# Scaling and negating the score maxima on ScalarE instead of VectorE in a local-attention kernel

**Profile.** How to read it: one execution, slowest core, us unless ns; L and a number is a source line. 1 busy time by engine, 2 the same in 40 slices (tenths; PEclk the granted TensorE clock), 3 DMA queues, 4 the chain that set the end, 5 groups by cost and what they waited for, 6 DMA issues and landing times.

```text
span 980.2 us, 16903 instructions
## 1 busy us (share of the span) xinstructions
PE 956.6 (98%) x6200; PEld 922.1 (94%) x6200; DVE 747.5 (76%) x1257; ACT 340.9 (35%) x861; POOL 313.5 (32%) x280
## 2 busy tenths in 40 slices
PE   7999789999999999999999999999999999999998
PEld 4777679999999999999999999999999999999998
DVE  6999967767767777677677688788787787777776
ACT  5899764444422122122121343343121221111111
POOL 6333846999600300001100577986003000000000
PEclk7999879999999999999999999999999999999999
DMA  7467447877797555676555587776875555765552
GB/s 277 145 214 254 151 155 269 321 285 281 292 361 268 219 206 194 257 252 234 221 218 204 208 323 276 296 279 234 342 265 194 194 197 208 271 235 216 195 194 86
DMA packets 43991, 232.57 MB, mean 237 GB/s; under 512 B 4752, under 2 KB 5008, under 8 KB 34704
## 3 DMA queue, kind: packets, MB, share of 16 engines
q1 hardware_dynamic: 43920, 231.63, 63.5%
HBM read 160.83 MB, written 70.78 MB: 236 GB/s over the span
## 4 chain that ended last, share of the span: by engine, by line
PE 89%; DVE 5%; DMA 2%; ACT 1%; POOL 1%; issue 1%; SPq 0%; DVEq 0%; POOLq 0%; ACTq 0%
PE ps L1072 17%; PE ps L1073 17%; PE ps L1074 17%; PE ps L1081 10%; PE ps L1082 10%; PE ps L1083 10%; DVE p_loc L723 2%; PE ps L945 1%; DMA a_kept<-a_mat 1%; PE ps L908 1%; DVE top L688 1%; PE ps L975 1%; PE ps L902 1%; ACT p_loc L534 1%; PE ps L1008 1%
## 5 line engine op out<-in xcount | busy, mean ns | idle before, releaser
L1072 PE MATMUL ps<-b_mat,a_mat 128*128 128x384 f32 x1008 | 338.2, 336 | 2.7 <-issue 1.6
L1073 PE MATMUL ps<-b_mat,a_mat 128*128 128x384 f32 x1008 | 337.5, 335 | 0.0
L1074 PE MATMUL ps<-b_mat,a_mat 128*128 128x384 f32 x1008 | 337.5, 335 | 0.0
L669 ACT ACTIVATE ps<-gate 128x768 f32<-128x768 f32 x72 | 58.8, 816 | 401.6 <-DVE gate L847 401.6
L1072 PEld LDWEIGHTS ps<-b_mat,a_mat 128*128 128x128 f32 x1008 | 189.7, 188 | 4.5 <-issue 2.8
L1081 PE MATMUL ps<-h_mat,o_mat 128*128 128x384 f32 x576 | 192.8, 335 | 0.3 <-DVE h_mat L792 0.2
L1083 PE MATMUL ps<-h_mat,o_mat 128*128 128x384 f32 x576 | 192.5, 334 | 0.0
L1082 PE MATMUL ps<-h_mat,o_mat 128*128 128x384 f32 x576 | 192.4, 334 | 0.0
L1073 PEld LDWEIGHTS ps<-b_mat,a_mat 128*128 128x128 f32 x1008 | 189.8, 188 | 0.0
L1074 PEld LDWEIGHTS ps<-b_mat,a_mat 128*128 128x128 f32 x1008 | 189.8, 188 | 0.0
L808 DVE TENSOR_TENSOR y_sum<-ps,y_sum 128x384 f32<-128x384 f32 x240 | 132.8, 554 | 65.1 <-PE ps L1083 65.1
(11 more groups left out here) (90 smaller groups left out, 1160.0 us busy)
## 6 DMA issues: line engine op xcount, KB each, us to landing
a_mat<-a_kept SPq DMA_DIRECT2D x48, 1792.0 KB, 7.3
a_kept<-a_mat SPq DMA_DIRECT2D x24, 1792.0 KB, 7.7
o_mat<-o_kept SPq DMA_DIRECT2D x48, 512.0 KB, 7.5
a_raw<-in_w_in SPq DMA_DIRECT2D x24, 512.0 KB, 3.6
o_kept<-o_mat SPq DMA_DIRECT2D x24, 512.0 KB, 3.8
qk_in<-in_qk_t SPq DMA_DIRECT2D x16, 576.0 KB, 5.0
x_raw<-activations SPq DMA_DIRECT2D x6, 1536.0 KB, 10.6
o_raw<-in_w_out SPq DMA_DIRECT2D x24, 256.0 KB, 2.9
```

The source lines that it names most:

```text
L669: nc.scalar.activation(both, gate[:], ACT.Sigmoid).then_inc(sig_done, 1)
L1072: nc.tensor.matmul(dst, w[:, 0, :], x[:, 0, :], start=(c == 0), stop=False)
L1073: nc.tensor.matmul(dst, w[:, 0, :], x[:, 1, :], start=False, stop=False)
L1074: last = nc.tensor.matmul(dst, w[:, 1, :], x[:, 0, :], start=False, stop=(c == 1))
```

**Timings so far.**

| | us |
|---|---|
| median of 3 runs | 979.59 (977.45 to 980.38) |
| profiled execution, time / span | 981.97 / 980.2 |
| TensorE busy | 956.6 (98%) |
| VectorE busy | 747.5 (76%) |
| ScalarE busy | 340.9 (35%) |
| GpSimd busy | 313.5 (32%) |

**Task.**

```python
def sm_attn(qq, kk, vv):                       # on q, k, v averaged over 4 neighbours
    s = scale * np.matmul(qq, kk.transpose(0, 1, 3, 2))
    s = s - np.max(s, axis=-1, keepdims=True)
    a = np.exp(s)
    a = a / (np.sum(a, axis=-1, keepdims=True) + 1e-09)
    return np.matmul(a, vv)
out_up = np.repeat(sm_attn(q_d, k_d, v_d), 4, axis=2)

mask = np.abs(pos[:, None] - pos[None, :]) < 4 # local branch, on the full q, k, v
scores = np.where(mask, scale * np.matmul(q, k.transpose(0, 1, 3, 2)), -1000000000.0)
scores = scores - np.max(scores, axis=-1, keepdims=True)
attn = np.exp(scores)
attn = attn / (np.sum(attn, axis=-1, keepdims=True) + 1e-09)
x = out_up + np.matmul(attn, v)                # 4 batches, 8 heads, 576 tokens, 64 per head
...
y = ((sigmoid(x @ w_gate) * (x @ w_val)) @ w_out)   # 2304 x 512, d_ff 1536
z = ((silu(y @ w_gate2) * (y @ w_val2)) @ w_out2)
```

**Patch.** VectorE's two multiplications a unit (`negate`) and their table `neg_scale` are dropped. ScalarE computes the same bias with a scaled copy: one instruction ahead of the full exponentials, two ahead of the rest exponentials (the local and the pooled scale differ), and waits for them. VectorE, ahead of taking maxima, now waits until ScalarE has read the maxima that stood in the same buffer two units before.

```diff
--- before.py
+++ after.py
@@ -154,7 +154,6 @@
             total = ab("total", [QB, 2, ROWS])
             total_eps = ab("total_eps", [QB, 2, ROWS])
             inv = ab("inv", [QB, 2, ROWS])
-            neg_scale = ab("neg_scale", [QB, ROWS])
             repeats = ab("repeats", [QB, ROWS])
             pooled_out = ab("pooled_out", [P, SD])
             x_out = ab("x_out", [P, 2, SEQ])
@@ -526,6 +525,8 @@
         def _(act_e):
             def exps_full(u, par):
 
+                act_e.wait_ge(maxed, 2 * u + 1)
+                nc.scalar.activation(bias[:, par, 0:LA], top[:, par, 0:LA], ACT.Copy, scale=-SCALE).then_inc(biased, 1)
                 act_e.wait_ge(biased, 2 * u + 1)
                 for head in range(2):
                     s = full_scores(head).rearrange("p (g k) -> p g k", k=KB)
@@ -538,6 +539,10 @@
 
             def exps_rest(u, par):
 
+                act_e.wait_ge(maxed, 2 * u + 2)
+                nc.scalar.activation(bias[:, par, LA:LG], top[:, par, LA:LG], ACT.Copy, scale=-SCALE)
+                nc.scalar.activation(bias[0:QT, par, LG:ROWS], top[0:QT, par, LG:ROWS], ACT.Copy,
+                                     scale=-POOL_SCALE).then_inc(biased, 1)
                 act_e.wait_ge(biased, 2 * u + 2)
                 for head in range(2):
                     n = local_group(head, FULL)
@@ -684,6 +689,8 @@
             def top_full(u, par):
 
                 dve.wait_ge(scored, 2 * u + 1)
+                if not isinstance(u, int) or u > 1:
+                    dve.wait_ge(biased, 2 * u - 3)
                 s = ps[0:QB, SCORE_BANK[0][0]:SCORE_BANK[0][1] + 1, 0:FULL * KB].rearrange("p a (g k) -> p a g k", k=KB)
                 nc.vector.tensor_reduce(top[:, par, 0:LA].rearrange("p (a g) -> p a g", g=FULL), s,
                                         AX.X, ALU.max).then_inc(maxed, 1)
@@ -691,6 +698,8 @@
             def top_rest(u, par):
 
                 dve.wait_ge(scored, 2 * u + 2)
+                if not isinstance(u, int) or u > 1:
+                    dve.wait_ge(biased, 2 * u - 2)
                 banks = slice(SCORE_BANK[1][0], SCORE_BANK[1][1] + 1)
                 nc.vector.tensor_reduce(top[:, par, LA:LG], ps[0:QB, banks, LAST_COL:LAST_COL + KB], AX.X, ALU.max)
                 s = ps[0:QT, banks, POOL_COL:POOL_COL + 2 * SD].rearrange("p a (g k) -> p a g k", k=SD)
@@ -699,13 +708,6 @@
 
             def columns(rest):
                 return slice(LA, ROWS) if rest else slice(0, LA)
-
-            def negate(u, rest, par):
-
-                dve.wait_ge(maxed, 2 * u + (2 if rest else 1))
-                cols = columns(rest)
-                nc.vector.tensor_tensor(bias[:, par, cols], top[:, par, cols], neg_scale[:, cols],
-                                        ALU.mult).then_inc(biased, 1)
 
             def add_eps(u, par):
 
@@ -760,7 +762,6 @@
                 n, pn = u + 1, 1 - par
                 if after:
                     top_full(n, pn)
-                    negate(n, False, pn)
                 add_eps(u, par)
                 invert(u, par)
                 norm_local(u, 0, FULL, par)
@@ -769,7 +770,6 @@
                 norm_pooled(u, par)
                 if after:
                     top_rest(n, pn)
-                    negate(n, True, pn)
                 if before:
                     copy_pooled(u - 1)
                     combine(u - 1, h - 1 + par, pn)
@@ -861,8 +861,6 @@
             nc.vector.memset(zeros[:], 0.0).then_inc(warm_zero, 1)
             nc.vector.memset(top[:], 0.0)
             nc.vector.memset(total[:], 1.0)
-            nc.vector.memset(neg_scale[:, 0:LG], -SCALE)
-            nc.vector.memset(neg_scale[:, LG:], -POOL_SCALE)
             nc.vector.memset(repeats[:, 0:LG], 1.0)
             nc.vector.memset(repeats[:, LG:], float(POOLED)).then_inc(rows_set, 1)
             dve.wait_ge(rows_set, 1)
@@ -874,9 +872,7 @@
             dve.wait_ge(first_step, 2)
             nc.vector.tensor_tensor(qk_sum[:, 0], qk_sum[:, 0], four[:, :, :, 3], ALU.add).then_inc(first_pooled, 1)
             top_full(0, 0)
-            negate(0, False, 0)
             top_rest(0, 0)
-            negate(0, True, 0)
             unit(0, 0, 0, before=False)
             unit(1, 0, 1)
             unit(2, 1, 0)
```

**Effect.** The kernel needs nearly the same time, 0.23% more.

The change made the kernel slower: 982.67 us (median of 20 runs, 979.04 to 986.05) against 979.69 us (20 runs, 976.33 to 981.99), a ratio of 1.0023 with a 95% interval of 1.0012 to 1.0034 (the two medians alone differ by 0.30%). Of the 20 runs of the change, 15 had a mean granted clock of TensorE of 0.981 to 0.984 and a median of 982.79 us, the other 5 had 0.988 to 0.991 and a median of 979.74 us. The ratios in this document leave out one run of 988.76 us, of the kernel with the rest maxima alone on ScalarE, which was more than 1.5% above the fastest run of its kernel. The profiled execution of the kernel after took 984.41 us, its span is 981.7 us; VectorE's busy time went from 747.5 to 738.9 us, ScalarE's from 340.9 to 347.8 us.

What follows compares the result with a forecast made beforehand. From 45 to 89 us three engines are nearly full and ScalarE's path lengthens units; later VectorE ends last. Terms: 1 to 2 us more, 2.5 to 4 less, about 0.4 less; sum 1 to 2 less, 978.2 us (974.5 to 982.5).

Steps and rivals of the forecast that it cites:

- The even units, from 45 to 89 us: Attention, 45 to 89 us: the copies lengthen a unit by 0.1 to 0.3 us, 1 to 2 us over eight units.
- The path: ScalarE, from copying rest transposes to the end of the full exponentials: the full-maxima copy there adds 0.25 to 0.3 us.
- The longer unit: Attention, 45 to 89 us: each unit 0.1 to 0.3 us longer, with VectorE's 0.2 us given back in part.
- the sorting of the copies: Units from 45 to 89 us: full copy (0.25 to 0.3 us) costs; rest copies (about 0.35 us) vanish in idle time.
- The relief in the later units: Attention, 89 to 143 us: VectorE ends last; its rest-maxima multiplication took 0.85 instead of 0.17 us while GpSimd worked.
- The step that failed: Attention, 89 to 143 us: ScalarE has room, 0.5 to 0.8 us less in each of five units, 2.5 to 4 us.
- The 0.4 us put down for the start: Start of the attention: about 0.4 us less.
- The other side: All units: copies cost 0.6 to 0.7 us each, ScalarE sets the pace, TensorE's clock falls more: 983.5 us; slower, chance 0.21.

**Why the prediction was wrong.**

The prediction was 978.2 us (974.5 to 982.5), a little faster; the kernel took 982.67 us, 0.23% slower (1.0012 to 1.0034). The main cause, as far as the runs show it, is the two copies that ScalarE now makes ahead of the rest exponentials in the later units. They put 0.3 us into ScalarE's order where it has no gap (in the kernel before it was busy for 8.00 of 8 us there). VectorE's addition to the softmax sums then falls 0.2 us behind the start of a GpSimd operation instead of 0.1 us ahead of it and takes 0.56 instead of 0.20 us; TensorE waits 0.88 instead of 0.19 us ahead of the transposes, its granted clock falls to the lower level, and that one unit, number 12 of 0 to 15, takes 11.34 instead of 9.07 us. Of nine traces the five with these copies in unit 11 show 10.7 to 11.7 us there and a granted clock of 0.50 to 0.54, the four without them 8.4 to 9.1 us and 1.00. Over all runs with a recorded clock, kernels with these copies had a mean granted clock of 0.986 or less in 36 of 68, kernels without them in 9 of 100; and of the change's own 20 runs the 15 at the lower clock took 982.79 us (median), the other five 979.74 us, which is the time of the kernel before (979.69 us).

- **The even units, from 45 to 89 us.** The prediction said that the copy ahead of the full exponentials lies on the path, that the two ahead of the rest vanish in 0.5 us of idle time, and that a unit gets 0.1 to 0.3 us longer. The path held: of the seven full scores from unit 5 to unit 11, five waited for ScalarE in one trace of the change and all seven in the other, against one before. The longer unit did not show: 7.33 and 7.22 us in the two traces of the change, 7.28 us before. Nor did the sorting of the copies: with the full maxima alone on ScalarE a unit took 7.19 us, with the rest maxima alone 7.43 us, the reverse of it. With VectorE's multiplications taken away and nothing put on ScalarE it took 7.08 us, so the relief is some 0.2 us, which the prediction gave back only in part. Each of these is one trace, and two traces of the same kernel differ by 0.1 us, so none of these differences is more than a hint.
- **The relief in the later units.** The prediction saw that VectorE's multiplications cost more there, beside GpSimd's work. That was right: without any negation the whole kernel was 4 to 5 us faster (ratio 0.9955, 0.9938 to 0.9972), and in the traces the stretch behind unit 11's scores was 4.2 us shorter. That this is near the 2.5 to 4 us forecast is in part luck: the forecast was the gain after paying for the copies, and the clock, which it left out, was also higher in that stretch (0.86 against 0.78 between 107 and 143 us).
- **The step that failed** is the gain of 2.5 to 4 us in the later units, by which ScalarE has room there and its 0.35 us of copies in place of a wait for VectorE leave 0.5 to 0.8 us less in each of five units. The size was read from one wait of 1.21 us and from five such waits in the whole trace, 5.6 us in all; but only three of them, 3.4 us, lie behind 89 us, and of the five multiplications of rest maxima there two were slow (0.85 and 0.81 us), the others took 0.17 us. The 0.4 us put down for the start can't be seen: unit 5 began at 45.00 and 44.18 us in the two traces of the change, at 44.82 us before. And ScalarE had no room where it counted. When the splits of the feed-forward activations begin, it was busy for 8.00 of 8 us even in the kernel before (95.48 to 103.48 us), and it is on the way to VectorE: the sums can't be inverted before the rest exponentials end. In place of the 3.4 us that ScalarE waited for VectorE, VectorE waited 5.3 us for the rest exponentials behind 89 us, against 1.7 us before. With only the rest maxima on ScalarE the kernel took 980.76 us (ratio 1.0014, 0.9993 to 1.0036), not the 977 to 978.5 us of this step; with only the full maxima 978.77 us (0.9989, 0.9970 to 1.0007).
- **The other side** was named as 983.5 us, by ScalarE setting the pace of all units and a lower clock in more of them. The time came near it, and half of the reason held: not a longer unit everywhere (7.33 and 7.22 against 7.28 us), but the clock. Three copies added with VectorE's work left as it was cost 3.6 us (ratio 1.0037, 1.0017 to 1.0058).
- **Paid through the clock.** On one chip the runs of the change with a mean granted clock of 0.988 to 0.991 took 979.59 us (median of 7), the kernel before at the same clock 980.17 us (19). Five of the 12 runs of the change lay at 0.982 to 0.986, with 980.95 to 985.65 us, and only two of 29 before. At the same clock gains and losses cancel; the more frequent lower clock makes the difference.

The Trainium skill (SBUF — State Buffer, "SBUF: two separate sides") says of the port pair that VectorE and GpSimd share that whichever instruction starts first holds it to its end while the other blocks, and it counts VectorE operations with two SBUF inputs among those that need it, against a GpSimd operation that reads SBUF; the trace agrees, since the addition that started at 100.90 us ended at 101.46 us, behind the GpSimd operation that ran from 100.72 to 101.42 us.

How the event in unit 12 makes up the 3 us in the median stays open. In the pair of traces read here the mean granted clock of the whole execution is 0.984 both before and after, so the spell at the lower clock behind unit 12 stands there in place of others, and part of its 2.27 us is won back by the end of the attention (2.23 us in all against 3.70 us at unit 14). A second trace of the change has the same event (10.71 us), a mean clock of 0.988 and 977.65 us, less than the 981.97 us of the kernel before's trace. What the runs show is the event in every trace with the copies, and the lower clock in more of the runs; the link between the two is argued. A kernel with the change in which GpSimd's additions were moved out of the way was not tried.

**What to carry to other kernels.**

Room on an engine is a matter of the unit, not of the stage: look at the busiest stretch of the target engine, and at what waits for its last instruction there, before moving 0.3 us to it. Where two engines meet within 0.2 us of each other over one resource, a small delay can turn their order, and the price is that of the wait that follows, here TensorE's clock, and not that of the delay. When times of the same kernel spread by half a per cent, sort them by granted clock before reading a cause from the median. And before reading 0.05 us a unit from a pair of traces, look at how far two traces of the same kernel lie apart, here 0.1 us a unit.

**What the runs showed of the hardware that was not expected.**

- TensorE was granted the lower of its two levels, 1.2 instead of 2.4 GHz, although none of its waits was long: in the kernel with three copies added it waited 0.88 and 0.64 us ahead of the two sets of full transposes, and from 8 to 12 us behind the start of the unit, which begins with the second set, the clock was 0.51. In the kernel before, with waits of 0.19 and 0.64 us at the same place, it stayed at 1.00.
- Runs of one kernel on one chip, without any change, lie between 0.983 and 0.996 of mean granted clock and between 976.62 and 982.40 us; those at 0.993 and above are mostly 3 us faster than those at 0.988 to 0.991.
- A scaled copy of 2 to 8 columns took ScalarE 0.19 to 0.26 us, and the next instruction, which waits for it, started 0.24 us after it. The Trainium skill (VectorE: DVE Perf Modes, "The TRN2 errata — SBUF-src ops pay a fixed extra latency per instruction") gives a formula for ScalarE's copies within SBUF from which 0.19 us follows as an estimate for 8 columns; the trace has a median of 0.212 us, so the measured copy is a little longer.
